# One guard and reciprocal per block for two attention tiles, and another order of ScalarE, VectorE and GpSimd work in the block

**Profile.** One profiled execution on the slowest core, in us unless ns is written; L12 is line 12 of the kernel. 1 busy time (PEld: TensorE's weight loads), 2 busy tenths in 40 slices (PEclk: granted clock), 3 DMA queues, 4 the chain that ended last, 5 costly groups with the idle time before them and its releaser, 6 DMA issues.

```text
span 801.0 us, 13619 instructions
## 1 busy us (share of the span) xinstructions
PE 771.3 (96%) x4337; PEld 673.7 (84%) x4337; DVE 520.5 (65%) x1055; ACT 495.4 (62%) x973; POOL 332.4 (42%) x352
## 2 busy tenths in 40 slices
PE   3799999999999999999999999989999999999997
PEld 1676676666676999999999999988899999999996
DVE  3878988988984753433433454566666667667665
ACT  2767777877865433433433343358777777777774
POOL 2546546546643960000000046654444444444443
PEclk9999999999999999999999999999999999999999
DMA  7667467456532420000000034410001001001001
GB/s 185 134 154 175 93 164 183 117 136 172 116 70 63 112 73 0 1 1 1 0 0 0 14 101 122 119 40 1 1 1 41 0 1 39 0 0 39 0 0 39
DMA packets 24465, 50.26 MB, mean 63 GB/s; under 512 B 3952, under 2 KB 6000, under 8 KB 24432
## 3 DMA queue, kind: packets, MB, share of 16 engines
q1 hardware_dynamic: 24400, 49.81, 24.0%
q10 hardware_dynamic: 32, 0.05, 0.0%
HBM read 26.25 MB, written 3.15 MB: 37 GB/s over the span
## 4 chain that ended last, share of the span: by engine, by line
PE 85%; DVE 7%; issue 4%; ACT 2%; DMA 1%; POOL 1%; DVEq 0%; ACTq 0%; POOLq 0%
PE bank_s L1097 32%; PE bank_t L1054 16%; PE bank_o L1054 16%; PE bank_o L994 6%; PE bank_t L976 6%; PE bank_s L952 6%; DVE neg_max L722 2%; DVE probsT L742 2%; PE bank_o L928 1%; DMA q_op<-q_hi 1%; DVE q_lo L691 1%; PE bank_o L936 1%; ACT probs L496 0%; DVE cl_one L718 0%; DVE cl_first L713 0%
## 5 line engine op out<-in xcount | busy, mean ns | idle before, releaser
L353 POOL TENSOR_SCALAR probs<-probs,row_inv 128x768 f32<-128x768 f32 x96 | 93.3, 972 | 113.3 <-DVE row_inv L735 113.3
L422 POOL TENSOR_TENSOR el_q<-el_a,el_v 128x384 f32<-128x384 f32 x64 | 65.1, 1017 | 130.4 <-DVE el_q L884 97.6
L400 POOL TENSOR_TENSOR win_lo<-stage,win_hi 128x512 fp32r<-128x512 f32 x16 | 21.3, 1330 | 191.8 <-DVE win_hi L834 191.8
L496 ACT ACTIVATE probs<-bank_s,neg_max 128x768 f32<-128x768 f32 x96 | 86.1, 899 | 20.2 <-DVE neg_max L722 19.9
L976 PEld LDWEIGHTS bank_t<-ident,probs 128*128 128x128 f32 x576 | 66.0, 142 | 37.6 <-DVE probsT L742 14.8
L722 DVE TENSOR_REDUCE neg_max<-bank_s 128x1 f32<-128x768 f32 x96 | 91.4, 952 | 9.1 <-PE bank_s L952 8.0
L976 PE MATMUL bank_t<-ident,probs 128*128 128x128 f32 x576 | 87.6, 281 | 9.2 <-DVE probsT L742 8.0
L952 PE MATMUL bank_s<-k_op,q_op 80*128 80x384 f32 (+1 forms) x384 | 84.1, 362 | 3.3 <-DMA k_op<-clT 2.5
L1054 PE MATMUL bank_o<-x_hi,win_lo 128*128 (+1 forms) x256 | 86.1, 336 | 0.0
L1054 PE MATMUL bank_t<-x_hi,win_lo 128*128 (+1 forms) x256 | 86.1, 336 | 0.0
L1054 PE MATMUL bank_t<-x_hi,win_hi 128*128 (+1 forms) x256 | 86.1, 336 | 0.0
(11 more groups left out here) (110 smaller groups left out, 1704.0 us busy)
## 6 DMA issues: line engine op xcount, KB each, us to landing
stage<-in_w SPq DMA_DIRECT2D x32, 256.0 KB, 2.8
stage<-in_m SPq DMA_DIRECT2D x32, 256.0 KB, 2.6
k_op<-k_hi SPq DMA_DIRECT2D x32, 192.0 KB, 3.0
q_op<-q_hi SPq DMA_DIRECT2D x16, 384.0 KB, 4.4
raw_q<-in_qT SPq DMA_DIRECT2D x8, 384.0 KB, 3.3
raw_k<-in_kT SPq DMA_DIRECT2D x8, 384.0 KB, 3.9
k_op<-k_lo SPq DMA_DIRECT2D x16, 192.0 KB, 4.7
q_op<-q_lo SPq DMA_DIRECT2D x16, 192.0 KB, 4.9
```

The costliest lines, as they stand in the source:

```text
L353: pool.tensor_scalar(probs[:, t % 4], probs[:, t % 4], row_inv[:, t % 4:t % 4 + 1], 1.0, ALU.mult, ALU.mult).then_inc(normed, 1)
L400: pool.tensor_tensor(lo[:, cols], stage[:, slot], hi[:, cols].bitcast(F32), ALU.subtract).then_inc(ready, 1)
L422: pool.tensor_tensor(el_q[:, f % 4], el_a[:, f % 2], el_v[:, f % 2], ALU.mult).then_inc(r_den, 1)
L496: act.activation(probs[:, t % 4].rearrange("p (i n) -> p i n", i=2), bank_s[:, 2 * (t % 2):2 * (t % 2) + 2, 0:HALF], ACT.Exp, bias=neg_max ...
```

**Starting point.**

| what | before |
| --- | --- |
| time, median of 3 runs (lowest to highest) | 801.09 us (800.14 to 802.39) |
| time of the profiled execution, and its span | 802.76 us, 801.0 us |
| busy over the span: TensorE matmul, VectorE, ScalarE, GpSimd | 771.3, 520.5, 495.4, 332.4 us |
| granted TensorE clock, mean | 0.996 |
| wait of GpSimd's scaling for the reciprocal, whole span | 113.3 us |
| wait of ScalarE's exponential for the row maximum, whole span | 20.2 us |

**Task.**

```python
q_assign = argmax(einsum('bhsd,hcd->bhsc', q_n, c_n)); k_assign = ...   # nearest of 16 centroids
mask = q_assign[:, :, :, None] == k_assign[:, :, None, :]
scores = where(mask, scale * q @ k.T, -1e9)
scores = scores - max(scores, axis=-1)
attn = exp(scores); attn = attn / (sum(attn, axis=-1) + 1e-9)
x = attn @ v                       # 2 batches x 8 heads, 768 tokens, 64 wide
x = softplus(x @ w_in) @ w_out     # 1536 x 512 -> 2048 -> 512
out = (P(h) / Q(h)) @ w_out2       # h = x @ w_in2, a rational function
```

**Change tried.** The reciprocal of both tiles of a block is now made in one guard and one reciprocal on two columns, in the next block after its first row maximum; GpSimd's scaling counts blocks in place of tiles. ScalarE runs the exponential of the block's first tile ahead of its copy of tile "one". VectorE's cluster steps and ScalarE's splits, mask rows and context copies are placed between the exponential (or the copy of "one") and the copy of "two", some in another block; GpSimd's two small tasks come one block earlier.

```diff
--- before.py
+++ after.py
@@ -349,7 +349,7 @@
                 pool.tensor_tensor(k_lo[:], raw_k[:], k_hi[:].bitcast(F32), ALU.subtract).then_inc(split_lo_k, 1)
 
             def scale_probs(g, t):
-                pool.wait_ge(inv_done, TILES * g + t + 1)
+                pool.wait_ge(inv_done, BLOCKS * g + t // 2 + 1)
                 pool.tensor_scalar(probs[:, t % 4], probs[:, t % 4], row_inv[:, t % 4:t % 4 + 1], 1.0, ALU.mult,
                                    ALU.mult).then_inc(normed, 1)
 
@@ -372,9 +372,9 @@
             def att_block(g, i, ahead=True):
                 scale_probs(g, 2 * i)
                 scale_probs(g, 2 * i + 1)
+                if ahead and i == 0:
+                    set_centroids(g + 2)
                 if ahead and i == 1:
-                    set_centroids(g + 2)
-                if ahead and i == 2:
                     low_k(g + 1)
                 if i in (3, 4):
                     low_of_piece(2 * g + i - 3, i - 3)
@@ -516,33 +516,32 @@
 
             def att_block(g, i, first=False, ahead=True):
                 one, two = 2 * i - LAG, 2 * i - LAG + 1
-                if not first and i == 2:
-                    context_hi(g - 1, 0, 0)
-                if i == 5:
-                    high_piece(2 * g + 1, 1, g + 1)
+                exps(g, 2 * i)
                 if not (first and one < 0):
                     copy_turned(g, one)
-                exps(g, 2 * i)
                 if ahead and i == 0:
                     copy_scores(g + 1)
-                if not first and i == 2:
-                    context_hi(g - 1, 0, 1)
                 exps(g, 2 * i + 1)
                 if i == 0:
                     high_piece(2 * g, 0, g + 1)
-                if not first and i == 4:
-                    context_hi(g - 1, 1, 0)
-                if not (first and two < 0):
-                    copy_turned(g, two)
                 if ahead and i == 1:
                     high_k(g + 1)
                 if ahead and i == 2:
                     high_q(g + 1)
                 if ahead and i == 3:
                     mask_rows(g + 1, 0)
+                if not first and i == 4:
+                    context_hi(g - 1, 1, 0)
+                    context_hi(g - 1, 1, 1)
+                if i == 5:
+                    high_piece(2 * g + 1, 1, g + 1)
+                if not (first and two < 0):
+                    copy_turned(g, two)
+                if ahead and i == 3:
                     mask_rows(g + 1, 1)
-                if not first and i == 4:
-                    context_hi(g - 1, 1, 1)
+                if not first and i == 1:
+                    context_hi(g - 1, 0, 0)
+                    context_hi(g - 1, 0, 1)
 
             high_k(0)
             high_q(0)
@@ -722,17 +721,17 @@
                 dve.tensor_reduce(neg_max[:, t % 4:t % 4 + 1], bank_s[:, 2 * (t % 2):2 * (t % 2) + 2, 0:HALF],
                                   mybir.AxisListType.XY, ALU.max, negate=True).then_inc(max_done, 1)
 
-            def guard(g, t):
-
-                dve.wait_ge(exp_done, TILES * g + t + 1)
-                i = t % 4
-                dve.tensor_scalar(row_sum_g[:, i:i + 1], row_sum[:, i:i + 1], 1e-9, None,
+            def guard(g, i):
+
+                dve.wait_ge(exp_done, TILES * g + 2 * i + 2)
+                both = slice(2 * i % 4, 2 * i % 4 + 2)
+                dve.tensor_scalar(row_sum_g[:, both], row_sum[:, both], 1e-9, None,
                                   ALU.add).then_inc(guard_done, 1)
 
-            def inverse(g, t):
-                dve.wait_ge(guard_done, TILES * g + t + 1)
-                i = t % 4
-                dve.reciprocal(row_inv[:, i:i + 1], row_sum_g[:, i:i + 1]).then_inc(inv_done, 1)
+            def inverse(g, i):
+                dve.wait_ge(guard_done, BLOCKS * g + i + 1)
+                both = slice(2 * i % 4, 2 * i % 4 + 2)
+                dve.reciprocal(row_inv[:, both], row_sum_g[:, both]).then_inc(inv_done, 1)
 
             def copy_turned(g, t):
                 dve.wait_ge(turned[1], TILES * g + t + 1)
@@ -753,17 +752,19 @@
                 one, two = 2 * i - LAG, 2 * i - LAG + 1
                 row_max(g, 2 * i)
                 if not (first and i == 0):
-                    guard(g, 2 * i - 1)
-                    inverse(g, 2 * i - 1)
+                    guard(g, i - 1)
+                    inverse(g, i - 1)
                 row_max(g, 2 * i + 1)
                 if not (first and one < 0):
                     copy_turned(g, one)
-                guard(g, 2 * i)
-                inverse(g, 2 * i)
                 if ahead and i == 0:
                     find_cluster(g + 1, 0)
                 if ahead and i == 1:
+                    find_cluster(g + 1, 1)
                     find_cluster(g + 1, 2)
+                    find_cluster(g + 1, 3)
+                if ahead and i == 2:
+                    find_cluster(g + 1, 4)
                 if not first and i in (2, 5):
                     context_lo(g - 1, i // 5, 0)
                     context_lo(g - 1, i // 5, 1)
@@ -772,12 +773,6 @@
                     low_q(g + 1, 1)
                 if not (first and two < 0):
                     copy_turned(g, two)
-                if ahead and i == 0:
-                    find_cluster(g + 1, 1)
-                if ahead and i == 1:
-                    find_cluster(g + 1, 3)
-                if ahead and i == 2:
-                    find_cluster(g + 1, 4)
 
             low_q(0, 0)
             low_q(0, 1)
```

**Outcome.** The kernel now needs 0.55% less time.

The changed kernel takes 797.5 us (median of 5 runs, 796.67 to 797.79) against 801.09 us before: a ratio of 0.9945, 95% interval 0.9932 to 0.9958. The prediction was 794.6 us with a range of 789.5 to 800.5.

What follows compares the result with a forecast made beforehand. The prediction took attention to be bound by a nearly full TensorE, idle where VectorE is late. It summed 6 + 1.5 - 0.9, about 6.5 us saved, to 794.6 us, range 789.5 to 800.5.

Steps and rivals of the forecast that it cites:

- The MLPs should only shift: In the MLPs after attention: bound by TensorE, they should only move in time; no gain or loss was counted.
- Takes 0.3 us of work off VectorE per block, and moves cluster work out of the way: In attention: one guard and reciprocal fewer per block, about 1 us over blocks 1 to 3; late row maximum freed.
- About 1 us in each of six pairs: In the six attention pairs with TensorE idle time: waits and slower turns cleared, about 1 us each, 6 us.
- The 0.2 us of slower turns: In each of the six pairs: some 0.2 us of turns slower than their fastest should be cleared.
- The waits: In each of the six pairs: TensorE's 0.78 us of waits, including 0.28 and 0.50 for VectorE's copies, should clear.
- The splits ahead of the second copy come close to the next turn: In attention blocks, on ScalarE: splits placed before the second copy leave little slack before the next turn; no size given.
- The reciprocal or the copy misses the turn in every block: Rival, in all 48 attention blocks: 0.3 us late each, 14 us lost, about 808.5 us; chance of slower 0.11.
- The stretch ahead of pair 1: Pair 0 of attention, led by VectorE: may give 1.5 us more.
- The end of attention: The last tile, now scaled behind its neighbour: costs up to one scaling, 0.9 us, once.

**Why the prediction was right in its range and wrong in its reason.**

**The main cause.** The kernel went from 801.09 to 797.5 us. Six of the eight pairs of heads, all with TensorE at full clock, gained 3.60 us of it because two parts of the change work together: one guard and reciprocal per block, and GpSimd's low part of k (the difference of k and its high part) one block earlier, away from VectorE's low part of q. With these two alone, and every other order as before, the kernel took 795.34 us and a pair of heads 27.94 us, against 28.97 before. The reciprocal per block alone made the kernel slower (803.48 us, 29.17 us a pair), the low part of k alone shortened the pair by 0.27 us (28.70). So +0.20 and -0.27 us apart, -1.03 us together. The reason for the bond was seen in the traces: VectorE's low part of q took 1.96 us before, 3.12 us with one reciprocal per block (GpSimd then scales two tiles in a row and goes on to the low part of k, and VectorE gets in behind both), and 1.49 us once the low part of k was moved. TensorE's wait behind it was 0.50, 1.22 and none.

**"The MLPs should only shift": right.** Attention ends 4.25 us earlier in the profiled executions. The 0.95 us by which the MLPs differ there is a stretch of 3.4 us at half clock, which the profile of before has in them and that of after has not. That the medians differ by 3.6 us, as much as the six pairs gained (3.60 us), is chance: executions with a mean granted clock of 1.000 are 2.9 us apart, so by estimate the change lost some 0.7 us outside these pairs.

**"Takes 0.3 us of work off VectorE per block, and moves cluster work out of the way": this step failed.** The 0.3 us was right: guard and reciprocal took 3.7 us of a pair before and 1.9 us after, 0.3 us a block. What failed is that the prediction paid for it as if VectorE's other tasks kept their length. They didn't: with the reciprocal per block alone, the low part of q grew from 1.96 to 3.12 us. The move of the low part of k was not in the sum at all, and it is the part without which the kernel gets slower: with it put back (and the cluster's last step behind the context work) the changed kernel took 807.12 us. The new order on VectorE and ScalarE, which the prediction counted as gain, costs: with the low part of k moved, it lengthened a pair from 27.94 to 28.38 us with the reciprocal per block, and from 28.70 to 30.45 us (811.2 us for the kernel) with reciprocals per tile. That the time fell in the range was therefore partly luck: a part that the sum left out turned the loss into a gain.

**"About 1 us in each of six pairs": the mis-sized term.** It was 0.60 us (3.60 in six). The 0.2 us of slower turns came as forecast: TensorE's busy time fell by 0.25 us. The waits did not: of 0.79 us of idle time 0.34 went. A wait of 0.23 us for VectorE's copy stayed in block 3. The cluster's last step, put ahead of the context work, now ran beside GpSimd's scaling and took 1.02 us in place of 0.56, and the row maximum behind it was 2.09 us behind its block's scores, against 2.40 before, where 1.00 us is possible. No run moved that step alone. With it at 0.56 us again and the low part of k put back, block 3 fell from 5.19 to 4.73 us, but block 2 stayed at 4.43 us (4.32 before), so the cause of that 0.1 us is open.

**"The splits ahead of the second copy come close to the next turn": right, and it cost.** In block 4 both context copies, 0.99 us, stand ahead of ScalarE's second copy, and block 5 took 4.52 us in place of 4.31. With one of them put back behind the copy it took 4.33 us, the pair 28.18 us and the kernel 795.69 us. That is 0.20 us of the 0.44 us that the new order costs; the rest lies in blocks 2 and 4 (0.10 and 0.13 us) and was not taken apart.

**"The reciprocal or the copy misses the turn in every block": didn't happen.** In the last pair, where nothing is done for a next one, five blocks took 21.65 us after and 21.63 us before. The 0.49 us of slack between the scaling and the turn was enough there.

**The small terms.** The stretch ahead of pair 1 was put at 1.5 us of gain. The profiles show 0.78 us, but that of before has 3.4 us at half clock there, up to 1.7 us by estimate, so the gain is not shown and a loss is likelier. Two other kernels, both at full clock there, bear this out: with the low part of k moved, pair 1 starts at 45.04 us with reciprocals per tile and at 47.34 us with one per block. Why the reciprocal per block costs 2.3 us there stays open. The end of attention, put at 0.9 us lost, lost 0.13.

**What to carry to other kernels.**

Work taken off an engine is worth what its queue gives back, not its length: before it is counted, look at what the neighbours of the freed place will run beside, above all where VectorE and GpSimd both read from SBUF. When two small tasks of these engines stand in the same block, shift one by a block and look at both durations; here that shift turned a loss of 0.20 us per pair into a gain of 1.03. Of a bundle of moves, time each part alone and in pairs: here two parts carried it together, and another took back 0.44 us per pair. And before you put down a few microseconds between two profiles to a change, compare the granted clock of the same stretch in both.

**What the runs showed of the hardware that was not expected.**

In these traces VectorE's operations with both inputs in SBUF waited for GpSimd's, whole instructions at a time. The two halves of the low part of q take 0.55 us each at their fastest, and took 3.12 us together behind a scaling (0.9 us) and the low part of k (2.13 us there). The cluster's last step took 0.56, 0.96, 1.02 or 1.59 us, by what GpSimd was doing beside it: each time that it was lengthened it ended 0.40 to 0.42 us after the GpSimd instruction beside it, at whatever point of that one it had started. GpSimd waited likewise: before, its scaling took 1.60 us in place of 0.9 beside the low part of q. The context subtraction, which reads one input from PSUM, kept its 1.14 us for two beside the same low part of k. The Trainium skill, page "SBUF — State Buffer", section "Who interferes with whom", says that a VectorE instruction with two SBUF inputs contends with a GpSimd instruction that reads SBUF, and that the port pair which these two engines share is an exclusive lock; these durations agree.

The guard became open to the same thing when it went from one column to two. At the end of attention, beside GpSimd's low part of a weight, it took 1.04 us; before, with one column, it took 0.15 us beside the same kind of instruction. It is no single case. In the kernel before, 24 guards start while GpSimd is at work, and none takes over 0.154 us. In the five profiles with two-column guards six do so, and these take 0.27 to 1.04 us; all the others take 0.15 to 0.17. The row of the kernel after, and of before, from the timelines of the tail:

```profile
242.08 1.27 POOL L360 TENSOR_TENSOR win_lo<-stage,win_hi 128x512 fp32r<-128x512 f32 x1 [0.73 <-ACT win_hi L479]
242.33 1.04 DVE L728 TENSOR_SCALAR row_sum_g<-row_sum 128x2 f32<-128x2 f32 x1
```

```profile
244.76 1.27 POOL L360 TENSOR_TENSOR win_lo<-stage,win_hi 128x512 fp32r<-128x512 f32 x1
...
245.03 0.15 DVE L729 TENSOR_SCALAR row_sum_g<-row_sum 128x1 f32<-128x1 f32 x1
```

The Trainium skill, page "VectorE: DVE Perf Modes", section "Mode 2×_2P", says that a one-input instruction with input and output in SBUF can use both read ports where the outermost dimension other than 1 is even (or odd and the same on both sides). Two columns meet that condition and one column has no such dimension; that this is why the two guards differ is inferred, and the rows agree. The median of the 48 guards of the kernel after is 0.157 us, so it cost little here.
